# Second attention stage: where the next batch's k, q and values are projected, and which engine ranks the gates and splits the tokens

## The edit

The order of the units in phase C becomes: the next batch's k (`K[0]`) in the third head, its q (`Q[0]`) and the values `V` in the fourth. Ahead of the loop, the prologue does k, q, values instead of values, k, q, and the weights are cut in that order. The ranks of the gates, a chain of dependent operations on 20 numbers per partition, go from VectorE to POOL, in a form with a subtraction and a comparison for each step (18 chained operations and one more). POOL also makes the high and low parts of the next batch's tokens, which ScalarE made (high) and POOL and VectorE shared (low). The gates' exponential and weights are taken one head later, and the low part of the first `y` one batch step later.

```diff
-        SEQ_C += [V[0], c[0], OUT[0], V[1], c[1], V[2], c[2], OUT[1], c[3], OUT[2], c[4]]
-        SEQ_C += [d_[0], V[3], OUT[3], d_[1], OUT[4], V[4], d_[2]] + K[0] + [d_[3]] + Q[0] + [d_[4]]
-        X2_STEP = 5
+        SEQ_C += [c[0], OUT[0], c[1], K[0][0], c[2], K[0][1], OUT[1], c[3], OUT[2], c[4]]
+        SEQ_C += [d_[0], V[0], Q[0][0], d_[1], Q[0][1], V[1], d_[2], OUT[3], V[2], d_[3], V[3], OUT[4], d_[4], V[4]]
...
-            SEQ_C, size, V + K[0] + Q[0], lambda x: x[0] != "OUT",
+            SEQ_C, size, K[0] + Q[0] + V, lambda x: x[0] != "OUT",
...
+            def gate_ranks(batch):
+                steps = 18
...
+                def chain(ins):
+                    step[0] += 1
+                    ins.then_inc(rank_step, 1)
+                    pool.wait_ge(rank_step, at(step[0], steps, batch))
+                    hold(pool)
+                chain(pool.tensor_copy(rank, rank0[:, :, :]))
+                for n in range(1, E):
+                    wins = ge[:, :, 0:E - n]
+                    chain(pool.tensor_tensor(wins, x[:, :, 0:E - n], x[:, :, n:E], ALU.subtract))
+                    chain(pool.tensor_single_scalar(wins, wins, 0.0, ALU.is_ge))
+                    chain(pool.tensor_tensor(rank[:, :, n:E], rank[:, :, n:E], wins, ALU.add))
+                    chain(pool.tensor_tensor(rank[:, :, 0:E - n], rank[:, :, 0:E - n], wins, ALU.subtract))
+                chain(pool.tensor_single_scalar(largest, rank, 0.5, ALU.is_lt))
+                chain(pool.tensor_tensor(largest, largest, x, ALU.mult))
+                chain(pool.tensor_tensor(largest[:, :, 0:2], largest[:, :, 0:2], largest[:, :, 2:4], ALU.add))
+                chain(pool.tensor_tensor(top, largest[:, :, 0:1], largest[:, :, 1:2], ALU.add))
+                chain(pool.tensor_single_scalar(gw[:, 3], rank, 1.5, ALU.is_lt))
+                pool.tensor_tensor(gw[:, 0], x, top.to_broadcast([P, NT, E]), ALU.subtract).then_inc(gate_in, 1)
...
             def values_c(d, kind):
                 wait_values(pool, kind, d)
+                if kind != "first":
+                    pool.wait_ge(gate_step, at(0, 5, d))
+                hold(pool)
+                gate_ranks(d)
                 for u in range(2):
...
                     if u == 0 and kind != "last":
-                        for j in range(POOL_X2):
+                        pool.wait_ge(phC.filled, at(units(phC, kind, Q[1][1])[0].end, phC.per, d))
+                        hold(pool)
+                        for j in range(DT):
+                            pool.tensor_copy(x2hi[:, j:j + 1, 0:S], xTv[:, bass.ds(at(DT + j, DT, d), 1), :]).then_inc(x2_hi, 1)
+                        for j in range(DT):
                             pool.wait_ge(x2_hi, at(DT + j + 1, DT, d))
                             hold(pool)
                             pool.tensor_tensor(x2lo[:, j:j + 1, 0:S], xTv[:, bass.ds(at(DT + j, DT, d), 1), :],
                                                x2hi[:, j:j + 1, 0:S], ALU.subtract).then_inc(x2_lo_pool, 1)
...
@@ ScalarE
-                act.activation(wvh[:, j, :], wv_raw[:, j, :], ACT.Copy).then_inc(w_hi, 1)
-            for hi_, raw in ((wkh, wk_raw), (wqh, wq_raw), (woh, wo_raw)):
+                act.activation(wkh[:, j, :], wk_raw[:, j, :], ACT.Copy).then_inc(w_hi, 1)
+            for hi_, raw in ((wqh, wq_raw), (wvh, wv_raw), (woh, wo_raw)):
...
-                        if x[1:] == (0, 0, 0):
+                        if x[1:] == (0, 1, 0):
                             gate_exp(d)
...
-                        if x[1:] == (1, 1, 3):
+                        if x[1:] == (1, 1, 4):
                             scaled(d, 0, at(1, 2, d))
-                        step = NT * (2 * x[1] + x[2]) + x[3] - X2_STEP
-                        if 0 <= step < DT and kind != "last":
-                            x2_split(d + 1, step)
...
@@ VectorE
-            gate_ranks(0, "first")
-            for x_, c in phC.plan["prologue"][NT:]:
+            for x_, c in phC.plan["prologue"][:-NT]:
                 qk_unit(c, -1, x_)
...
-                        if (u, h, i) == (0, 0, 2):
+                        if (u, h, i) == (0, 1, 2):
                             gate_weights(d)
...
-                        if (u, h, i) == (1, 1, 4):
-                            y_low(0, d)
-                        if POOL_X2 <= NT * g + i - X2_STEP < DT and kind != "last":
-                            x2_low(d + 1, NT * g + i - X2_STEP)
+                        if (u, h, i) == (0, 0, 1) and exists(d, -1):
+                            y_low(0, d - 1)
...
-                    elif x_ == V[-1]:
-                        gate_ranks(d + 1, "middle")
```

More of the change, by code:

```diff
@@ L360, in attention_moe_experts_kernel @@
         SEQ_C = [a[0], K[1][0], a[1], K[1][1], a[2], Q[1][0], a[3], Q[1][1], a[4]] + b
-        SEQ_C += [V[0], c[0], OUT[0], V[1], c[1], V[2], c[2], OUT[1], c[3], OUT[2], c[4]]
-        SEQ_C += [d_[0], V[3], OUT[3], d_[1], OUT[4], V[4], d_[2]] + K[0] + [d_[3]] + Q[0] + [d_[4]]
-        X2_STEP = 5
+        SEQ_C += [c[0], OUT[0], c[1], K[0][0], c[2], K[0][1], OUT[1], c[3], OUT[2], c[4]]
+        SEQ_C += [d_[0], V[0], Q[0][0], d_[1], Q[0][1], V[1], d_[2], OUT[3], V[2], d_[3], V[3], OUT[4], d_[4], V[4]]
         phC.bodies = B
         phC.plan, phC.per, phC.per_bank = lay_ring(
-            SEQ_C, size, V + K[0] + Q[0], lambda x: x[0] != "OUT",
+            SEQ_C, size, K[0] + Q[0] + V, lambda x: x[0] != "OUT",
             lambda x: x[0] != "V" and not (x[0] in "QK" and x[1] == 0), OUT, B)
         gate_step, gate_in, gate_exped = sem("gate_step"), sem("gate_in"), sem("gate_exped")
+        rank_step = sem("rank_step")
         y_hi, y_lo = sem("y_hi"), sem("y_lo")
         x2_hi, x2_lo, x2_zero, x2_lo_pool = sem("x2_hi"), sem("x2_lo"), sem("x2_zero"), sem("x2_lo_pool")
-        POOL_X2 = 3
         o_stored = [sem(f"o_stored{i}") for i in range(NT)]
@@ L763, in _ @@
             last.then_inc(c_consts, 1)
+            def gate_ranks(batch):
+                steps = 18
+                step = [0]
+                x = ve[:, :, NQ:NV]
+                top, rank, largest = g1[:, 0, :].unsqueeze(2), gw[:, 2], gw[:, 0]
+                def chain(ins):
[15 more added lines that the diff above has]
+                chain(pool.tensor_single_scalar(gw[:, 3], rank, 1.5, ALU.is_lt))
+                assert step[0] == steps
+                pool.tensor_tensor(gw[:, 0], x, top.to_broadcast([P, NT, E]), ALU.subtract).then_inc(gate_in, 1)
+            for e_ in range(E):
+                last = pool.memset(rank0[:, :, e_], float(E - 1 - e_))
+            last.then_inc(c_consts, 1)
+            pool.wait_ge(c_consts, 9)
             def values_c(d, kind):
                 wait_values(pool, kind, d)
+                if kind != "first":
+                    pool.wait_ge(gate_step, at(0, 5, d))
+                hold(pool)
+                gate_ranks(d)
                 for u in range(2):
@@ L1032, in wait_x2 @@
                     return
-                pe.wait_ge(x2_lo, at(POOL_X2, DT - POOL_X2, count))
-                pe.wait_ge(x2_lo_pool, at(-POOL_X2, POOL_X2, count))
+                pe.wait_ge(x2_lo_pool, at(-DT, DT, count))
             def project(c, d, x, count):
@@ L1041, in project @@
                 wait_slot_free(pe, phC, c, d)
-                wait_x2(count)
+                very_first = isinstance(count, int) and count == 1 and x == K[0][0]
+                if not very_first:
+                    wait_x2(count)
                 for j in range(DT):
+                    if very_first:
+                        pe.wait_ge(x2_lo, j + 1)
+                        pe.wait_ge(w_cut, j + 1)
                     last = product(pe, bank_of(c)[:, 0:HALF],
@@ L1050, in values @@
                 wait_slot_free(pe, phC, c, d)
-                first = isinstance(count, int) and count == 1
-                if not first:
-                    wait_x2(count)
+                wait_x2(count)
                 ts = slice(t * P, (t + 1) * P)
                 for j in range(DT):
-                    if first and t == 0:
-                        pe.wait_ge(x2_lo, j + 1)
-                        pe.wait_ge(w_cut, j + 1)
                     last = product(pe, bank_of(c)[:, 0:NV], (x2hi[:, j, ts], x2lo[:, j, ts]),
@@ L1076, in _ @@
                 if x[0] == "V":
+                    pe.wait_ge(w_cut, DT + 2)
                     values(c, 0, x[1], 1)
                 else:
-                    pe.wait_ge(w_cut, DT + (1 if x[0] == "K" else 2))
+                    if x[0] == "Q":
+                        pe.wait_ge(w_cut, DT + 1)
                     project(c, 0, x, 1)
@@ L1601, in _ @@
                 x2_low(0, j)
-                weight_low(j + 1, wvl[:, j, :], wv_raw[:, j, :], wvh[:, j, :])
-            for n, (lo_, raw, hi_) in enumerate(((wkl, wk_raw, wkh), (wql, wq_raw, wqh), (wol, wo_raw, woh))):
+                weight_low(j + 1, wkl[:, j, :], wk_raw[:, j, :], wkh[:, j, :])
```

(23 more changed lines are left out.)

## What the kernel has to compute

```python
# 1. attention with a cumulative bias, 4 batches x 8 heads, 576 positions, 64 wide
scores = scale * (q @ k.T) + min(-(cum_i - cum_j), 0), causal; attn_out = softmax(scores) @ v
# 2. mixing over positions and a feed-forward layer, 512 -> 2048 -> 512
u = x + ((x.T @ U) @ V).T;  x = u + relu(u @ w_ch1) @ w_ch2
# 3. four attention experts of width 64, the best two of them by gate per token
logits = x @ w_gate                       # 4 per token
w = softmax over the 2 largest logits
for e in range(4):
    q, k, v = x @ wq[e], x @ wk[e], x @ wv[e]
    out += (e is among the 2) * w * (softmax(causal(scale * q @ k.T)) @ v @ wo[e])
```

## Baseline

| | before |
|---|---|
| median of three runs | 1022.09 us (1021.63 to 1028.9) |
| profiled execution, its own time | 1024.05 us |
| span of its trace | 1022.2 us |
| mean granted TensorE clock | 0.955 |
| PE busy | 910.1 us (89%) |
| DVE busy | 511.2 us (50%) |
| ACT busy | 454.8 us (44%) |
| POOL busy | 163.0 us (16%) |
| chain that ended last | PE 76%, DVE 8%, issue 7%, ACT 3%, DMA 3% |

### Profiler output for the unedited kernel

The page is one execution under the profiler, slowest core; times in us unless marked ns, Lnnn a source line. Parts: engine busy times, 40 slices in busy tenths (PEclk is TensorE's granted clock), DMA queues, the critical chain, the costliest instruction groups (busy, mean ns, idle before and its releaser), DMA issues.

```text
span 1022.2 us, 16696 instructions
## 1 busy us (share of the span) xinstructions
PE 910.1 (89%) x5228; PEld 767.9 (75%) x5228; DVE 511.2 (50%) x1338; ACT 454.8 (44%) x1158; POOL 163.0 (16%) x151
## 2 busy tenths in 40 slices
PE   7999999989838999999999999999878889778884
PEld 4777777777636888888888888889877768767763
DVE  4787888888728533311221131121446674756661
ACT  3778787777715332111111011011337465566562
POOL 3536354444120000000000000000012020020000
PEclk9999999999969999999999999999988889999897
DMA  8556555564201232300000000000000111112111
GB/s 201 149 142 155 133 150 138 140 150 111 64 12 42 64 122 74 72 0 1 1 1 1 1 1 1 1 0 2 1 24 24 36 36 59 30 39 62 44 59 59
DMA packets 94852, 61.31 MB, mean 60 GB/s; under 512 B 68288, under 2 KB 76720, under 8 KB 94800
## 3 DMA queue, kind: packets, MB, share of 16 engines
q1 hardware_dynamic: 93600, 60.33, 22.3%
q10 hardware_dynamic: 1200, 0.30, 0.1%
HBM read 41.53 MB, written 4.92 MB: 45 GB/s over the span
## 4 chain that ended last, share of the span: by engine, by line
PE 76%; DVE 8%; issue 7%; ACT 3%; DMA 3%; POOL 1%; SPq 0%; DVEq 0%; ACTq 0%; POOLq 0%
PE slot L786 10%; PE slot L788 9%; PE slot L787 9%; PE ptp L830 7%; PE ptp L786 7%; PE ptp L788 7%; PE ptp L787 7%; PE O L856 6%; PE slot L810 4%; PE slot L811 4%; DMA KX<-QK 2%; PE slot L908 2%; DVE QK L1435 1%; PE ptp L840 1%; PE slot L814 1%
## 5 line engine op out<-in xcount | busy, mean ns | idle before, releaser
L1113 ACT ACTIVATE Pb<-biased,row_min 64x576 f32<-64x576 f32 (+4 forms) x240 | 144.8, 603 | 120.1 <-DVE row_min L1365 118.4
L1565 DVE SCALAR_TENSOR_TENSOR hlo<-ptp,hhi 128x512 fp32r<-128x512 f32 (+1 forms) x80 | 51.0, 638 | 282.6 <-ACT hhi L1253 282.6
L1253 ACT ACTIVATE hhi<-ptp 128x512 fp32r<-128x512 f32 (+1 forms) x80 | 44.4, 555 | 325.3 <-PE ptp L788 325.3
L830 PE MATMUL ptp<-identf,Pb 128*128 128x128 f32 (+1 forms) x720 | 116.5, 272 | 38.2 <-issue 36.6
L1376 DVE TENSOR_TENSOR PTlo<-ptp,PThi 128x320 fp32r<-128x320 f32 (+4 forms) x240 | 116.1, 484 | 22.2 <-ACT PThi L1126 18.7
L810 PE MATMUL slot<-QK 128*128 128x288 f32 (+4 forms) x288 | 103.2, 363 | 20.4 <-DMA KX<-QK 18.7
L830 PEld LDWEIGHTS ptp<-identf,Pb 128*128 128x128 f32 (+1 forms) x720 | 74.5, 144 | 59.2 <-issue 53.2
L786 PE MATMUL ptp<-uhi,w1hi 128*128 128x512 f32 (+1 forms) x320 | 118.2, 369 | 0.0
L787 PE MATMUL ptp<-ulo,w1hi 128*128 128x512 f32 (+1 forms) x320 | 118.1, 369 | 0.0
L786 PE MATMUL slot<-hhi,w2hi 128*128 128x512 f32 (+1 forms) x320 | 117.9, 368 | 0.3 <-DVE hlo L1565 0.3
L788 PE MATMUL ptp<-uhi,w1lo 128*128 128x512 f32 (+1 forms) x320 | 118.0, 369 | 0.0
(11 more groups left out here) (158 smaller groups left out, 1786.2 us busy)
## 6 DMA issues: line engine op xcount, KB each, us to landing
KX<-QK SPq DMA_DIRECT2D x48, 288.0 KB, 3.9
ncum<-neg_cum SPq DMA_DIRECT2D x32, 288.0 KB, 3.9
norm<-factors SPq DMA_DIRECT2D x48, 144.0 KB, 3.1
qkn<-in_q SPq DMA_DIRECT2D x32, 128.0 KB, 3.1
vn<-in_v SPq DMA_DIRECT2D x32, 128.0 KB, 3.0
w1raw<-in_moe_w_ch SPq DMA_DIRECT2D x16, 256.0 KB, 2.8
w2raw<-in_moe_w_ch SPq DMA_DIRECT2D x16, 256.0 KB, 3.0
out<-osb SPq DMA_DIRECT2D x16, 256.0 KB, 2.0
```

The costliest lines, as they stand in the source:

```text
L830: last = pe.transpose(ptp[n % 2][:, j * w:(j + 1) * w], Pb[i][0:w, j * P:(j + 1) * P], identf[0:w, 0:w])
L1113: act.activation(Pb[i][0:w, 0:n], biased[0:w, m % 2, 0:n], ACT.Exp, bias=row_min[0:w, m % 10:m % 10 + 1], scale=-1.0, accum_out=row_sum[u] ...
L1565: dve.scalar_tensor_tensor(out=hlo[f % 2][:, 0:n], in0=hidden_bank(c, f), scalar=0.0, in1=hhi[f % 2][:, 0:n], op0=ALU.max, op1=ALU.subtrac ...
```

## Measured

Faster: a run takes 2.8% less time than it did.

| | before | after |
|---|---|---|
| median | 1022.42 us (4 runs) | 995.87 us (994.23 to 998.5, 4 runs) |
| ratio, 95% interval | | 0.972 (0.9684 to 0.9755) |
| profiled execution / span of its trace | 1024.05 / 1022.2 us | 994.8 / 992.7 us |
| the changed stage, from its first fill on POOL to the end of the span | 289.3 us (from 732.86) | 261.6 us (from 731.13) |
| granted TensorE clock, mean | 0.955 | 0.960 |

The change makes the kernel 26.5 us faster at the median. In the two traces the stage that is changed gives 27.8 us; the stages ahead of it ended 1.7 us earlier, and up to 5.2 us later in the traces of the experiments, which have the same code there.

A forecast was written before the change was run, and what follows sets the result against it. TensorE was taken to set the pace in the second attention stage, held up at fixed places. Gains of 13.5, 4 and 5 us make 22.5; less 4.5 given back, 18 us: 1022 - 18 = 1004 us, range 990 to 1017.

The forecast's parts named there:

- The turn from batch to batch: At three turns between batches, k's exchange ending a head earlier takes back 4.5 of 5 us each: 13.5 us.
- TensorE's wait for the low part of the next batch's tokens: Splitting the tokens wholly on POOL and early ends TensorE's wait for x2lo, 4.5 us in all: gains 4 us.
- The beginning of the stage: At the second attention stage's start, k and q ahead let the exchange run under the values: about 5 us.
- Given back: POOL delaying VectorE, fuller last head, first output without values ahead: 1 us per batch, 0.5 at the end, 4.5 us.
- The way to a slower kernel: 19 POOL rank operations taking 24 us hold ScalarE about 7.5 us per batch: 1034 us; over 1% slower, chance 0.07.

## Review

### Why the prediction was right about the direction and short in size

The main cause: the change keeps TensorE fed at each turn from one batch to the next, that is from the fourth score tile of the third head to the fourth of the next batch's first head. There its idle time fell from 6.2 us to 0.4 us, its granted clock rose from 0.96 to 1.00, and the turn fell from 38.4 to 30.3 us; over three turns that is 26.5 us by which the stage became shorter. Two parts of the change make it together, and neither is enough. With the new order but the gates' ranks on VectorE, the kernel took 1016.4 us (ratio 0.9925 to the kernel before on the same chip); with the ranks on POOL but the old order, 1012.3 us (0.9891); with neither, 1023.1 us (0.9981); with both, 995.9 us (0.972); the tokens are split on POOL in all four. In the traces the ranks are the larger part (13.2 us of the stage alone, against 5.6 us for the order alone), though the intervals of the two times overlap (0.985 to 0.9933 and 0.9895 to 0.9955): 4.3 us of small dependent operations stood in VectorE's fixed order between the last values and the minima and low parts that TensorE waits for.

Point by point, against the forecast of 1004 us (990 to 1017), which was the sum of three gains and one loss:

- The turn from batch to batch was to give 4.5 us each, 13.5 in all. This was the step that failed in size: it measured 9.9, 8.1 and 8.5 us. I had counted the idle time in a window of 16 us, 5 us, and nothing for the clock. The whole turn had 6.2 us idle, and behind the wait for the exchange the clock was granted at 0.63 for 4 us; without idle time TensorE made seven more matmuls in 2.4 us less. The cause was also weighted wrongly: I argued from the exchange of k and named the ranks in passing, while in the stage the ranks alone give more than the order alone.
- TensorE's wait for the low part of the next batch's tokens was to give 4 us: the wait is gone, but the first half of a batch, where it stood (from the fourth score tile of the first head to the fourth of the third), took 28.07 and 27.87 us before and 28.45 and 28.00 us after. The gates' weights now stand there together with a sum and a scaling on VectorE, and POOL's operations delay four of these steps by 1.8 us together, which makes a new pause of 3.8 us on TensorE and a clock of 0.50 behind it. With the tokens on POOL and the gates' weights late, but the old order and the ranks on VectorE, these halves took 26.88 and 26.98 us, so some gain was there, but the prologue with the first batch and the end of the stage took 5.5 us more, and the kernel was not measurably faster (0.9981, 0.9962 to 1.0001).
- The beginning of the stage, with the first exchange of k under the values, was to give 5 us: the first score starts 20.4 us after the stage's first fill instead of 26.0, 5.6 us earlier. At the fourth tile of the first batch's third head 3.7 us of it are left.
- Given back, by POOL's delays and a fuller last head, were to be 4.5 us: the end of the stage, from the last batch's first head on, lost 1.9 us, the first halves 0.5 us. The give-back was real but about half as large, beside the token gain that did not show.
- The way to a slower kernel was that the 19 operations of the ranks would cost 1.26 us each on POOL and hold ScalarE's exponential up, for 1034 us. They took 0.20 to 0.27 us as a rule, 0.39 us with the hand-over to the next, 7.6 us in all in the first batch (752.27 to 759.83) and 8.4 us in the next, and the exponential behind the first head never waited for them. A price for operations on 20 numbers per partition was taken from operations on 576 and 640.

Together: 18 us forecast, 13.0 more at the turns, 4 less from the tokens, 1.3 less at the beginning, 2.1 less given back, make the 27.8 us of the stage in the traces; the medians differ by 26.5 us. The misses run both ways (15.1 us against 5.3 us) and partly cancel. That 995.9 us lies inside the range owes more to this and to the width of the range than to the terms.

What stays open: why the two parts bring 8.7 us more together than apart. The traces place 4.8 us of it in the first turn, and 3.6 of these in TensorE's busy time, which is the clock: that turn kept TensorE busy for 28.2 us with neither part, 29.9 us with the order alone, 27.8 us with the ranks alone and 25.9 us with both, at granted clocks of 0.95, 0.85, 0.95 and 1.00. Part of it may be the place of the ranks, which stand straight ahead of the next batch's first minimum when they are on VectorE in the new order. No run isolates it. Also open is what would shorten the first half of a batch: moving the gates' weights by one score tile left it at 28.08 us, and giving the tokens back to ScalarE and VectorE made it 29.75 us.

### What to carry to other kernels

Where a stage waits for several things in a row, price the turn as a whole: idle time plus what the clock costs behind it. Here 5.8 us less idle time made the turn 8.1 us shorter. A wait that ends in a DMA may be long because an engine upstream was busy with something small and in order; look at what that engine did just before, and try both parts, since either alone gave less than half of the gain. And moving one block of work by one step did not help here, where the engine kept the same total in the same few microseconds.

### What the hardware showed that was not expected

- A small TENSOR_TENSOR of VectorE with both inputs in SBUF waits for whole POOL operations, again and again: with the ranks on VectorE while POOL subtracted tokens, four operations in a row took 1.32 us each instead of 0.17, against POOL's 5.46 us for four. The Trainium skill, page "SBUF — State Buffer", section "SBUF: two separate sides", says that the pair of ports that the two share is an exclusive lock held for a whole instruction, for VectorE operations with two SBUF inputs or in a 2-port mode. By that rule the traces agree: in the changed kernel VectorE's subtraction with one input in PSUM took its usual 0.56 us beside a running POOL operation (at 877.32 us of the trace), a TENSOR_REDUCE behind it 0.17 us, while a TENSOR_SCALAR on 5 numbers took 1.13 us and ended with POOL's operation.
- The clock made a wait's price uneven. In the kernel before, behind a wait of 3.55 us for the exchange, the clock was granted at 0.63 for 4 us. With the old order and the ranks on POOL, TensorE waited 2.71 us at the first turn and was granted 0.54 for the next 3.7 us; at the two later turns it waited 2.73 and 2.82 us, and the mean clock of both turns was 1.00.
- A shorter longest pause did not bring a higher clock: with the tokens back on ScalarE and VectorE no pause of the transposes in the first half exceeded 1.8 us, and the granted clock there was 0.77, against 0.88 with one pause of 3.8 us.
